# EPS added from a tile, an earlier key maximum and more identity products in the opening of a linear-attention and two-MoE kernel

## What was changed

A tile `eps` holds EPS in ten columns, and the two steps of VectorE that add EPS to a sum of the keys (C) or of the queries (Q) take it as a second tensor operand in place of an immediate. In VectorE's list A0 stands ahead of H1, M1 ahead of B0 and A1, and M2 behind H2. In TensorE's list D0 stands ahead of A2, and 15 identity products stand where 7 did. A pad of 16 floats for each partition is put in front of the tiles `h_act`, `h_hi`, `h_lo`, so that they and all tiles behind them move by 64 bytes, and those behind `zeros` by the size of `eps` as well.

```diff
         xd_hi = sb("xd_hi", [P, KC, SLOTS], F32R)
         pad = sb("pad_kqv", [P, 2 * J * DH + 4 * (QJ + RJ) * DH + 2 * J * (DH + 1) - KC * SLOTS])
+        pad = sb("pad_128", [P, 16])
...
         zeros = sb("zeros", [G, P])
+        eps = sb("eps", [P, 2 * (QJ + RJ)])
...
-        POOL_CONSTS, DVE_CONSTS = 10, 15
+        POOL_CONSTS, DVE_CONSTS = 10, 16
...
-        FIRST_DVE = order("H0 M0 H1 A0 M1 A1 B0 M2 Q0 B1 H2 C0 Q1 A2 B2 H3 C1 M3 Q2 A3 X0 W0 C2 B3 X1 Q3 X2 C3 W2 X3")
+        FIRST_DVE = order("H0 M0 A0 H1 M1 B0 A1 Q0 B1 H2 M2 C0 Q1 A2 B2 H3 C1 M3 Q2 A3 X0 W0 C2 B3 X1 Q3 X2 C3 W2 X3")
         FIRST_ACT = order("E0 K0 E1 E2 K1 W0 C0 D0 W1 K2 X0 C1 D1 W2 E3 X1 C2 D2 K3 W3 X2 D3 C3 W4 X3 S0")
         FIRST_POOL = order("M0 M1 M2 Q0 Q1 W1 M3 Q2 Q3 W3 W4")
-        FIRST_PE = order("A0 Z1 A1 B0 Z1 B1 Z3 C0 Z2 A2 D0 B2 C1 X0 A3 D1 C2 X1 B3 D2 U0.0 U3.0 U1.0 X2 C3 D3 U2.0 U2.1 U2.2 U1.1 X3 "
+        FIRST_PE = order("A0 Z2 B0 Z3 A1 Z2 B1 Z5 C0 Z3 D0 A2 B2 C1 X0 A3 D1 C2 X1 B3 D2 U0.0 U3.0 U1.0 X2 C3 D3 U2.0 U2.1 U2.2 U1.1 X3 "
                          "U1.2 U0.1 U0.2 U1.3 U0.3 U2.3 U4.0 U4.1 U3.1 U3.2 U3.3 U4.2 U4.3")
...
             dve.memset(seen[:, :], 0.0).then_inc(dve_consts, 1)
+            dve.memset(eps[:, :], EPS).then_inc(dve_consts, 1)
...
-            dve.wait_ge(dve_consts, 14)
+            dve.wait_ge(dve_consts, 15)
...
                     dve.wait_ge(kv_step, 3 * n + 1)
-                    dve.tensor_scalar(den[:, 0:1], den[:, 0:1], EPS, None, ALU.add).then_inc(kv_step, 1)
+                    dve.tensor_tensor(den[:, 0:1], den[:, 0:1], eps[:, 0:1], ALU.add).then_inc(kv_step, 1)
...
                     dve.wait_ge(q_step, 3 * n + 1)
-                    dve.tensor_scalar(stat, stat, EPS, None, ALU.add).then_inc(q_step, 1)
+                    dve.tensor_tensor(stat, stat, eps[:, 0:stat.shape[1]], ALU.add).then_inc(q_step, 1)
```

## The computation

```python
def _attn_ref(q, k, v):                       # q, k, v: (4, 8, 576, 64), float32
    q_s = np.exp(q - np.max(q, axis=-1, keepdims=True))
    q_s = q_s / (np.sum(q_s, axis=-1, keepdims=True) + 1e-09)
    k_s = np.exp(k - np.max(k, axis=2, keepdims=True))
    k_s = k_s / (np.sum(k_s, axis=2, keepdims=True) + 1e-09)
    kv = np.einsum('bhsd,bhse->bhde', k_s, v)
    return np.einsum('bhsd,bhde->bhse', q_s, kv)

x = attention output as (2304, 512)
gate = 1.0 / (1.0 + np.exp(-(x @ w_gate)))    # w_gate, w_val: (512, 1536)
x = (gate * (x @ w_val)) @ w_out              # w_out: (1536, 512)
# then a mixture of 8 experts, one for each row (argmax of x @ w_gate2),
# 576 places for each expert: relu(x @ w1[e]) @ w2[e], times the gate's probability
```

## Where the time went without the edit

| | |
|---|---|
| median of 3 runs | 744.1 us (742.38 to 744.54) |
| profiled execution | 743.41 us, span 741.8 us |
| TensorE (PE) busy | 726.3 us, 98% of the span |
| VectorE (DVE) / ScalarE (ACT) / GpSimd (POOL) busy | 368.3 / 280.5 / 241.4 us |
| chain that ended last | PE 94%, DVE 3%, issue 1%, DMA 1%, ACT 1% |

### Its profile

How to read it: one execution, slowest core, us unless ns; L and a number is a source line. 1 busy time by engine, 2 the same in 40 slices (tenths; PEclk the granted TensorE clock), 3 DMA queues, 4 the chain that set the end, 5 groups by cost and what they waited for, 6 DMA issues and landing times.

```text
span 741.8 us, 11654 instructions
## 1 busy us (share of the span) xinstructions
PE 726.3 (98%) x4372; PEld 658.4 (89%) x4372; DVE 368.3 (50%) x887; ACT 280.5 (38%) x473; POOL 241.4 (33%) x216
## 2 busy tenths in 40 slices
PE   6999999999999999999999999999999999999996
PEld 5798899999899989999999989999988988988984
DVE  6656534553466545664365338723873533533521
ACT  3757652113344344443311141433324434423432
POOL 3568641222333333242232122252015321411212
PEclk7999999999999999999999999999999999999998
DMA  9991049940111121111100002321106451342231
GB/s 234 282 323 41 17 115 28 270 108 1 44 49 49 49 49 44 48 49 33 43 1 1 1 24 76 114 76 46 44 2 219 147 182 61 125 170 94 69 127 49
DMA packets 51015, 64.97 MB, mean 88 GB/s; under 512 B 12692, under 2 KB 39320, under 8 KB 50840
## 3 DMA queue, kind: packets, MB, share of 16 engines
q1 hardware_dynamic: 46808, 54.87, 28.5%
q0 software_dynamic: 4160, 9.48, 4.1%
HBM read 49.33 MB, written 15.00 MB: 87 GB/s over the span
## 4 chain that ended last, share of the span: by engine, by line
PE 94%; DVE 3%; issue 1%; DMA 1%; ACT 1%; SPq 0%; POOL 0%; DVEq 0%; ACTq 0%; POOLq 0%
PE val_ps L1246 9%; PE val_ps L1248 9%; PE val_ps L1247 9%; PE gate_ps L1246 8%; PE gate_ps L1248 8%; PE gate_ps L1247 8%; PE acc_ps L1353 7%; PE acc_ps L1355 7%; PE acc_ps L1354 7%; PE acc_ps L1475 4%; PE acc_ps L1477 4%; PE acc_ps L1476 4%; PE attn_ps L1282 1%; PE rank_ps L1311 1%; PE misc_ps L1311 1%
## 5 line engine op out<-in xcount | busy, mean ns | idle before, releaser
L669 POOL TENSOR_TENSOR h_lo<-h_act,h_hi 128x384 fp32r<-128x384 f32 x72 | 87.3, 1212 | 258.0 <-ACT h_hi L836 258.0
L1117 DVE TENSOR_TENSOR h_act<-val_ps,h_act 128x384 f32<-128x384 f32 x71 | 39.6, 557 | 168.5 <-PE val_ps L1248 166.3
L836 ACT ACTIVATE h_hi<-h_act 128x384 fp32r<-128x384 f32 x72 | 37.8, 525 | 224.2 <-DVE h_act L1117 224.1
L1050 DVE SCALAR_TENSOR_TENSOR product_buf<-row_buf,wr_all 128x512 bf16<-128x512 f32 x144 | 108.9, 793 | 0.2
L1246 PE MATMUL val_ps<-x_hi,wv_hi 128*128 128x384 f32 x280 | 96.1, 343 | 0.0
L1248 PE MATMUL val_ps<-x_hi,wv_lo 128*128 128x384 f32 x280 | 94.2, 336 | 0.0
L1246 PE MATMUL gate_ps<-x_hi,wg_hi 128*128 128x384 f32 x276 | 94.0, 341 | 0.0
L1247 PE MATMUL val_ps<-x_lo,wv_hi 128*128 128x384 f32 x280 | 94.0, 336 | 0.0
L1248 PE MATMUL gate_ps<-x_hi,wg_lo 128*128 128x384 f32 x276 | 92.7, 336 | 0.0
L1247 PE MATMUL gate_ps<-x_lo,wg_hi 128*128 128x384 f32 x276 | 92.5, 335 | 0.0
L1353 PE MATMUL acc_ps<-wo_hi,h_hi 128*128 128x512 f32 x216 | 88.9, 411 | 0.0
(11 more groups left out here) (262 smaller groups left out, 1496.5 us busy)
## 6 DMA issues: line engine op xcount, KB each, us to landing
w_raw<-in_moe_w SPq DMA_DIRECT2D x36, 512.0 KB, 5.0
moe_rows<-row_buf SPq DMA_DIRECT2D x18, 256.0 KB, 2.3
out_rows<-zeros SPq DMA_DIRECT2D x1, 4608.0 KB, 24.3
v_buf<-in_v SPq DMA_DIRECT2D x28, 144.0 KB, 4.2
k_buf<-in_k SPq DMA_DIRECT2D x13, 288.0 KB, 3.3
wg_raw<-in_moe_w_gate SPq DMA_DIRECT2D x6, 512.0 KB, 11.8
wv_raw<-in_moe_w_val SPq DMA_DIRECT2D x6, 512.0 KB, 12.3
wo_raw<-in_moe_w_out SPq DMA_DIRECT2D x6, 512.0 KB, 12.7
```

Source lines behind the costliest of these rows:

```text
L669: pool.tensor_tensor(h_lo[:, s, :], h_act[:, s, :], h_hi[:, s, :].bitcast(F32), ALU.subtract).then_inc(h_lo_set, 1)
L836: act.activation(h_hi[:, s, :], h_act[:, s, :], ACT.Copy).then_inc(h_hi_set, 1)
L1050: dve.scalar_tensor_tensor(out=product_buf[:, x % 2, :], in0=row_buf[:, g, :], scalar=1.0, in1=wr_all[:, e, :], op0=ALU.mult, op1=ALU.mult ...
L1117: dve.tensor_tensor(h_act[:, s, :], val_bank(u, f)[:, 0:T], h_act[:, s, :], ALU.mult).then_inc(gated, 1)
```

## Measured

Slower: a run takes 0.76% more time than it did.

The changed kernel took 748.92 us (median of 5 runs, 747.86 to 749.79) where the kernel before took 744.09 us: a ratio of 1.0076, 95% interval 1.0063 to 1.0089, so 0.8% slower. Measured again beside the experiments, it took 750.72 us against 743.33 us, 1.0099 (1.0068 to 1.0129).

The account below looks back on a forecast made before the run. TensorE, gapless from about 28 us, was taken to bound the kernel, so only its earlier start or products' pace counted. Gains of 0.7 + 0.3 = 1.0 us, other moves nearly cancelling, gave 743.1 us, range 740.3 to 745.6 us.

Parts of the forecast that it names:

- The step that failed: VectorE's six-column EPS addition at 19.45 us: with two tensors it would not wait for GpSimd, about 1.8 us less on VectorE.
- The second half of the same step: TensorE from about 28 us is gapless at full clock: only an earlier start or another pace of products moves the time.
- The step about VectorE's 1.8 us: VectorE at 19.5 us: about 1.8 us saved on adding EPS to six columns, not all of it reaching TensorE.
- The step about the opening, 1.0 us earlier: TensorE's opening: first layer product 0.7 us earlier, near 23.55 us; X2 and what follows perhaps 0.3 us more.
- more identity products: TensorE's opening: eight more may hold the clock at 2.4 GHz, but DMA holds ScalarE's split of weights, so nothing credited.
- The way to the other side that was named: Steady products: moved tiles slow them, 0.5% on 726.3 us, giving about 747 us; slower overall had chance 0.13.

## Afterwards

### Why the prediction was wrong

The prediction was 743.1 us with a range of 740.3 to 745.6 us; the measured time was 748.92 us, 0.8% slower than before. No difference had a chance of 0.60, and slower, which it was, 0.13.

**The main cause: one addition of one column waited 6.4 us for GpSimd.** Adding EPS to the keys' sum used an immediate and one column, and took 153 to 155 ns in all its 16 places in the kernel before. With EPS from a tile it took 159 to 6439 ns. The 6439 ns are one instruction at 60.20 us, which ended at 66.64 us, just behind three GpSimd instructions in a row that ended at 66.62 us. TensorE waited 3.04 us for what stood behind it on VectorE, and its clock then fell to 1.2 GHz for about 3 us (granted clock 0.50 from 69 to 72 us; products of the first layer took 0.52 us instead of 0.33). With the keys' addition alone put back to an immediate, and everything else of the change kept, the kernel took 743.01 us beside 742.96 us for the kernel before. With nothing but this addition changed in the kernel before, it took 749.59 us. With this one instruction of the 16 put back it took 744.84 us, beside 750.72 us for the changed kernel. In each of the three profiles that have the long addition, TensorE fell 4.6 us further behind the kernel before between 57 and 78 us. That is nearly all of the 4.8 us of the first measurement. The two other medians are 6.6 and 7.4 us above the kernel before, and what makes up the rest of those is not shown.

**The step that failed: that the addition of two tensors would not wait for GpSimd.** The prediction saw rightly that VectorE's addition of six columns, 2.01 us at 19.45 us, stood behind GpSimd's split of weights. From this it expected that two tensors in place of the immediate would not wait. The trace of the kernel before already held rows against it, which the prediction did not use: the low part of a weight is also made by VectorE from two tiles in SBUF, and it took 1.23 us at best and 2.22 us at worst (from 29.09 us, while GpSimd was at a split until 30.23), whereas the product of a tile in PSUM with one in SBUF never waited (0.56 us at 63.32 us, inside GpSimd's split from 63.02 to 65.42). Duration ns of each line, least/median/most:

```profile
L1027 DVE TENSOR_TENSOR wg_lo<-wg_raw,wg_hi x6: 1227/1458/2218, 22.4 to 81.2; 128x1024 fp32r<-128x1024 f32 x6
```

```profile
L1117 DVE TENSOR_TENSOR h_act<-val_ps,h_act x71: 540/558/559, 34.3 to 516.0; 128x384 f32<-128x384 f32 x71
```

```profile
L985 DVE TENSOR_SCALAR kv_den<-kv_den x16: 153/154/155, 14.1 to 352.1; 128x1 f32<-128x1 f32 x16
```

What waits for GpSimd, by the rows of this case, is VectorE with two inputs streamed from SBUF, and the form with an immediate on six or ten columns (0.17 us alone, 0.44, 0.91 and 2.01 us when it met GpSimd). What doesn't is the form with an immediate or a scalar from a tile on one column (153 to 156 and 212 to 217 ns), and an input from PSUM beside one from SBUF (540 to 559 ns). The Trainium skill has the same division in "SBUF — State Buffer", section "Who interferes with whom": a VectorE instruction with two SBUF inputs contends with a GpSimd instruction that reads SBUF, and one with at most one SBUF input, outside the modes that use two ports, does not. With the one-column form counted as free, which its 16 times of 153 to 155 ns bear out, the keys' addition goes by that rule from the free kind to the contending kind, and the queries' addition stays contending. The traces agree with both: up to 6.44 us for the keys' addition, and 1.22 us for the queries' addition from the tile where it met GpSimd's split.

**The second half of the same step: where the change acts.** The prediction held that only an earlier start of TensorE's continuous stretch, or another pace of its products, can move the time. It weighed the queries' addition only, which met GpSimd at 19.45 us, and put the keys' addition at nothing without a reason: it never asked what the edit does to the keys' addition, which had not shown any wait to be cured. The same edit could only make that one worse. It also took the opening as the place where the change acts, though the helper that was edited runs for every batch; the loss arose at 60 us, inside the stretch that was taken to be unbroken, as a wait of 3.04 us.

**The step about VectorE's 1.8 us: right in the changed kernel's trace by luck, and it bought nothing.** The queries' addition took 0.17 us there, because it came at 18.27 us, before GpSimd started at 18.50 us. With the keys' addition put back it came in the middle of GpSimd's split and took 1.22 us, and ended with it. Nor did the 1.8 us reach TensorE as expected. VectorE's split of a weight moved up from 22.40 to 20.04 us and held GpSimd in its turn, whose next instruction took 1.82 us instead of 0.82, so that the normalising which TensorE waits for ended at 23.42 us instead of 23.00. The two other profiles in which the queries' addition did not wait have a GpSimd instruction of 1.81 us in the same place.

**The step about the opening, 1.0 us earlier: not borne out.** With the keys' addition put back the first layer product began at 22.59 us in the profiled execution, 1.64 us before that of the kernel before (24.23 us), though the queries' addition had waited 1.22 us in it. The median was the same, with an interval of -0.1% to +0.2% that can hold a gain of 0.8 us at most. The opening differs between executions by the place of the half clock. In the changed kernel's trace it lay under the first layer's products, and what follows them was 1.3 us late instead of early. With the keys' addition put back and 7 identity products in place of 15 it lay there too, and that kernel took 743.24 us, beside 743.01 us with 15. So more identity products, for which the prediction credited nothing, brought nothing that can be seen.

**The way to the other side that was named, moved tiles that slow the steady products, was not it.** The distance between the two traces was 5.9 us at 74 us, 5.7 us at 355 us and 5.5 us at the end, so nothing was lost there, and the kernel with all moved tiles kept and the keys' addition put back took as long as the kernel before.

Open remains why VectorE did not get its turn between GpSimd's three instructions at 60 us. In the same trace the same one-column addition did get it between two splits that stood back to back: it started at 79.85 us and ended at 80.93 us, with the first of them, and the second followed from 80.88 us. Open also is how the 1.5 us left with one addition put back arise: its trace shows no loss between 58 and 340 us, where eleven of the fifteen others stand. No run took GpSimd's work away from the spot at 60 us.

### What to carry to other kernels

Before an operand of a small VectorE instruction is turned from an immediate into a tile, look at the same line in the trace for each width: its least and greatest duration tell whether it waits for GpSimd at all. If the greatest equals the least although GpSimd was at work beside some of them, there is nothing to cure; if a scalar from a tile is needed, the scalar form (212 to 217 ns here) keeps one streamed input, where the two-tile form took up to 6439 ns. And an edit in a helper is to be costed at every call, above all where GpSimd has several long instructions in a row.

### What the runs showed of the hardware

A VectorE instruction can wait for more than the one GpSimd instruction that it meets: at 60 us it stood behind three in a row, 6.43 to 6.44 us for an addition of one column that takes 0.16 us alone, in each of the three profiles that had it (two of the changed kernel, one of the kernel with this addition changed alone). It need not: 20 us later, in the same trace, it waited for one of two only.

```profile
78.54 2.38 POOL L682 TENSOR_TENSOR wv_lo<-wv_raw,wv_hi 128x1024 fp32r<-128x1024 f32 x1
...
79.85 1.08 DVE L989 TENSOR_TENSOR kv_den<-kv_den,eps 128x1 f32<-128x1 f32 x1
...
80.88 2.40 POOL L682 TENSOR_TENSOR wo_lo<-wo_raw,wo_hi 128x1024 fp32r<-128x1024 f32 x1
```

GpSimd waits for VectorE as well: with VectorE's split of a weight from 20.04 to 21.95 us beside it, a GpSimd instruction that takes 0.82 us alone took 1.82 us.

The granted TensorE clock of the opening fell in every trace, but not at the same place: it was 0.50 from 12 to 16 us and 1.00 from 24 us on in the kernel before, and 1.00 up to 20 us and then 0.52 from 24 to 28 us in the changed one. In the second profile of the very same changed kernel it was 0.50 from 16 to 24 us:

```profile
16.00:20.00 4.00, 3.19 (x31) 2.36 (x32) 2.65 (x7) 1.79 (x5) 0.00 (x0) 0.50 1.19 224
20.00:24.00 4.00, 2.93 (x35) 2.50 (x33) 3.10 (x6) 3.57 (x7) 3.24 (x2) 0.50 1.02 342
24.00:28.00 4.00, 4.00 (x20) 2.91 (x17) 2.98 (x8) 3.16 (x7) 1.67 (x2) 0.77 1.10 223
```

The Trainium skill says in "TensorE: Matmul & The Clock Gate", section "What's actually happening", that the chip's watch over TensorE's activity runs freely and isn't reset when a kernel starts; two profiles of one kernel with the half clock at two places agree with it, but don't prove it. A gain in such an opening is to be judged by the median of many runs, not by one trace.
